# Attention tiles and first DFTs interleaved in another order, with own banks for some keys and one P

**Profiler page.** The page is one execution under the profiler, slowest core; times in us unless marked ns, Lnnn a source line. Parts: engine busy times, 40 slices in busy tenths (PEclk is TensorE's granted clock), DMA queues, the critical chain, the costliest instruction groups (busy, mean ns, idle before and its releaser), DMA issues.

```text
span 937.9 us, 14531 instructions
## 1 busy us (share of the span) xinstructions
PE 914.0 (97%) x5778; PEld 818.4 (87%) x5778; DVE 330.9 (35%) x590; ACT 231.3 (25%) x537; POOL 181.1 (19%) x207
## 2 busy tenths in 40 slices
PE   7889999999999999999999999999999999999998
PEld 6778878889899989899999898889899999999997
DVE  5968796354222222222231224451212122221211
ACT  4866863232111111111111111311111121211110
POOL 1736568484000000000000783000000000000000
PEclk9999999999999999999999999999999999999999
DMA  9999545321100001001003454860010201010000
GB/s 209 223 195 211 154 128 177 107 90 45 52 1 34 35 1 41 28 1 68 1 1 110 129 170 124 275 208 18 1 68 1 67 0 67 0 67 1 34 1 35
DMA packets 109502, 74.45 MB, mean 79 GB/s; under 512 B 71872, under 2 KB 86912, under 8 KB 109444
## 3 DMA queue, kind: packets, MB, share of 16 engines
q1 hardware_dynamic: 105924, 68.84, 26.6%
q0 software_dynamic: 1152, 3.88, 1.2%
q10 hardware_dynamic: 2368, 0.92, 0.5%
HBM read 54.74 MB, written 18.88 MB: 78 GB/s over the span
## 4 chain that ended last, share of the span: by engine, by line
PE 93%; DVE 2%; SPq 2%; DMA 1%; issue 1%; ACT 0%; ACTq 0%; DVEq 0%
PE ps L693 29%; PE ps L695 28%; PE ps L694 28%; PE ps L790 2%; PE ps L762 2%; PE ps L718 2%; DMA k_in<-in_k 1%; PE ps L775 1%; SPq L371 1%; PE ps L738 1%; DVE unl L1361 0%; DVE sc L1249 0%; DVE eo L1277 0%; DVE un L1345 0%; DVE ub L1479 0%
## 5 line engine op out<-in xcount | busy, mean ns | idle before, releaser
L1452 DVE SCALAR_TENSOR_TENSOR hl<-ps,hh 128x384 fp32r<-128x384 f32 x168 | 93.6, 557 | 426.9 <-ACT hh L1165 426.8
L693 PE MATMUL ps<-unh,w1h 128*128 128x384 f32 x672 | 229.3, 341 | 0.7 <-DVE unl L1361 0.5
L695 PE MATMUL ps<-unh,w1l 128*128 128x384 f32 x672 | 226.3, 337 | 0.0
L694 PE MATMUL ps<-unl,w1h 128*128 128x384 f32 x672 | 225.7, 336 | 0.0
L1165 ACT ACTIVATE hh<-ps 128x384 fp32r<-128x384 f32 x168 | 82.7, 492 | 516.6 <-PE ps L695 516.6
L695 PE MATMUL ps<-w2h,hl 128*128 128x512 f32 x504 | 199.3, 395 | 0.0
L694 PE MATMUL ps<-w2l,hh 128*128 128x512 f32 x504 | 198.9, 395 | 0.0
L693 PE MATMUL ps<-w2h,hh 128*128 128x512 f32 x504 | 195.9, 389 | 0.0
L693 PEld LDWEIGHTS ps<-unh,w1h 128*128 128x128 f32 x672 | 126.3, 188 | 7.2 <-issue 1.0
L694 PEld LDWEIGHTS ps<-unl,w1h 128*128 128x128 f32 x672 | 126.3, 188 | 5.0
L695 PEld LDWEIGHTS ps<-unh,w1l 128*128 128x128 f32 x672 | 126.1, 188 | 0.0
(11 more groups left out here) (130 smaller groups left out, 907.5 us busy)
## 6 DMA issues: line engine op xcount, KB each, us to landing
w_raw<-in_moe_w_ch SPq DMA_DIRECT2D x56, 256.0 KB, 3.7
xt<-x_out SPq DMA_DIRECT2D x20, 256.0 KB, 3.7
ub<-u_mid SPq DMA_DIRECT2D x6, 768.0 KB, 4.6
x_out<-ub SPq DMA_DIRECT2D x6, 768.0 KB, 3.6
q_in<-in_q SPq DMA_DIRECT2D x16, 256.0 KB, 5.4
v_in<-in_v SPq DMA_DIRECT2D x16, 256.0 KB, 4.8
yd<-x_out SPq DMA_DIRECT2D x16, 256.0 KB, 4.8
u_out<-yd SPq DMA_DIRECT2D x16, 256.0 KB, 3.1
```

The source lines that it names most:

```text
L693: mm(out_, lhs[0], rhs[0], start=first, stop=False)
L694: mm(out_, lhs[0], rhs[1], start=False, stop=False)
L695: return mm(out_, lhs[1], rhs[0], start=False, stop=last)
L1452: nc.vector.scalar_tensor_tensor(hl_[:, j % 2, :], ps[:, j % 2, 0:BLK], 0.0, hh_[:, j % 2, :].bitcast(F32), ALU.max, ALU.subtract)\
```

**Timings so far.**

| | before |
|---|---|
| median of 3 runs | 939.36 us (939.11 to 941.93) |
| profiled execution: time, span | 939.74 us, 937.9 us |
| granted TensorE clock, mean | 0.998 |
| TensorE busy | 914.0 us (97%) |
| VectorE busy | 330.9 us (35%) |
| ScalarE busy | 231.3 us (25%) |
| GpSimd busy | 181.1 us (19%) |

**Computes.**

```python
def _attn_ref(q, k, v):
    scores = scale * np.matmul(q, k.transpose(0, 1, 3, 2))
    mask = (rel >= 0) & (rel < 64)
    scores = np.where(mask, scores, -1000000000.0)
    scores = scores - np.max(scores, axis=-1, keepdims=True)
    attn = np.exp(scores)
    attn = attn / (np.sum(attn, axis=-1, keepdims=True) + 1e-09)
    return np.matmul(attn, v).astype(np.float32)

def _moe_ref(x, w_ch1, w_ch2):
    X = np.fft.fft(x, axis=1)
    X = np.fft.fft(X, axis=2)
    mixed = np.real(X).astype(np.float32)
    u = x + mixed
    ...
```

**Modification.** It reorders, per engine:

- K_APART 9 to 11 and P_APART 6 to 7: keys of tiles 9 and 10 go to bank 5, P of tile 6 to banks 6 and 7. Copies of the keys of tiles 7 and 8 go from VectorE to ScalarE (`K_SHARED`).
- TensorE: seq of batch 0, unit 0, from tile 6 to tile 7, behind the last copy of those keys; in batches 2 and 3 `channels` steps 1 and 2 stand ahead of the transposes of P.
- VectorE: `combine` ahead of the mask; in batch 1 the odd sum and the low parts of eo stand behind mask and maximum. The low part of eo's end goes from the fifth tile of a batch to the first tile of the next one.
- ScalarE: in tile 6 the high part of eo behind the exponentials; y's first unit in tile 7.
- GpSimd: the first fold of the end, and one split of the channel table, earlier.

```diff
--- before.py
+++ after.py
@@ -319,9 +319,10 @@
         def v_loaded(eng, b, t):
             eng.wait_ge(v_set[t], 16 * (V_DIRECT[t] * (b + 1) + len(V_HALVES[t]) * max(b + 1 - V_COPIED, 0)))
 
-        K_APART = 9
-
-        P_APART = 6
+        K_APART = 11
+        K_SHARED = 7
+
+        P_APART = 7
 
         def p_bank(n):
             return 6 if n < P_APART else 0
@@ -606,15 +607,22 @@
                 pool.dma_start(ch_raw[:, c, :], dft_ch_d[:, c, :]).then_inc(ch_in[c], 16)
 
             for t in range(NT):
+                if t == NT - 1:
+                    for c in range(FT):
+                        load_ch(c)
+                    pool.dma_start(mirror[:, :, :], mirror_d).then_inc(mirror_set, 16)
+                    fold_end(0)
+                    pool.wait_ge(end_folded, 1)
                 copy_v(t)
                 if 1 <= t < 1 + KT:
                     load_seq(t - 1)
                 if t >= 2:
                     pool.wait_ge(seq_in[t - 2], 16)
                     split(seq_raw[:, t - 2, :, :], seqh[:, t - 2, :, :], seql[:, t - 2, :, :], tables_ready)
-            for c in range(FT):
-                load_ch(c)
-            pool.dma_start(mirror[:, :, :], mirror_d).then_inc(mirror_set, 16)
+            def split_ch(c):
+                pool.wait_ge(ch_in[c], 16)
+                split(ch_raw[:, c, :], chh[:, c, :], chl[:, c, :], tables_ready)
+
             for n in range(TILES):
                 b, t = divmod(n, NT)
                 if t == 0 and b >= 1:
@@ -636,12 +644,14 @@
                 if t in (2, 3) and b == 3:
                     split_w2(t - 2, 0)
                 if t == 4:
-                    fold_end(b)
+                    if b >= 1:
+                        fold_end(b)
                     even(b, 1)
+                if n == NT - 1:
+                    split_ch(0)
                 if n == NT:
-                    for c in range(FT):
-                        pool.wait_ge(ch_in[c], 16)
-                        split(ch_raw[:, c, :], chh[:, c, :], chl[:, c, :], tables_ready)
+                    for c in range(1, FT):
+                        split_ch(c)
                     pool.wait_ge(mirror_set, 16)
             add_dft(LAST - 1, 0)
             even(LAST, 0)
@@ -858,17 +868,20 @@
                     flip(mC, 0, 0, 0, bank=2, banks=2)
                     flip(mC, 0, 0, 1, bank=7, banks=2)
                 if t == 2 and b >= 1:
+                    if b == 1:
+                        pe.wait_ge(k_copied, K_APART)
+                        seq(0, 0)
                     seq(b - 1, 1)
                 if t == 3 and b >= 1:
                     seq(b - 1, 3)
-                transpose_probs(n)
-                if n + 4 < TILES:
-                    transpose_qk(n + 4, 1)
                 if t == 0 and b >= 2:
                     channels(b - 2, 1)
                 if t == 1 and b >= 2:
                     channels(b - 2, 2)
-                if t == 1 and b >= 1:
+                transpose_probs(n)
+                if n + 4 < TILES:
+                    transpose_qk(n + 4, 1)
+                if t == 1 and b >= 2:
                     seq(b - 1, 0)
                 if t == 2 and b >= 1:
                     seq(b - 1, 2)
@@ -1091,13 +1104,15 @@
                 if n + 4 < TILES:
                     copy_q(n + 4)
                 copy_probs(n)
-                if K_APART <= n + 4 < TILES:
+                if K_SHARED <= n + 4 < TILES:
                     copy_k(n + 4)
                 if t == 2 and b >= 1:
+                    if b == 1:
+                        y_high(0, 0)
                     y_high(b - 1, 1)
                 if t == 3 and b >= 1:
                     y_high(b - 1, 3)
-                if t == 1 and b >= 1:
+                if t == 1 and b >= 2:
                     eo_high(b - 1, 0)
                 if n == TILES - 2:
                     y_high(b - 1, 4)
@@ -1108,7 +1123,9 @@
                     eo_high(b - 1, 1)
                 if t == 1 and b >= 2:
                     z_sine(b - 2, 2)
-                if t == 1 and b >= 1:
+                if t == 1 and b == 1:
+                    eo_high(0, 0)
+                if t == 1 and b >= 2:
                     y_high(b - 1, 0)
                 if n == TILES - 4:
                     deviation(0, 0)
@@ -1369,39 +1386,43 @@
             copy_k(2)
             for n in range(TILES - 1):
                 b, t = divmod(n, NT)
-                if t == 2 and b >= 2:
-                    combine(b - 2, 2)
+                if t < KT and b >= 2:
+                    combine(b - 2, t)
                 masked(n + 1)
-                if t < 2 and b >= 2:
-                    combine(b - 2, t)
                 if n == 0:
                     copy_k(3)
+                if n == NT + 2:
+                    eo_low(0, 0)
                 maximum(n + 1)
-                if t == 2 and b >= 1:
+                if t == 2 and b >= 2:
                     y_low(b - 1, 0)
                 if t == 3 and b >= 1:
                     y_low(b - 1, 2)
                 if t == 4 and b >= 1:
                     y_low(b - 1, 4)
-                if t == 1 and b >= 1:
+                if t == 1 and b >= 2:
                     eo_low(b - 1, 1)
                     eo_low(b - 1, 0)
+                if t == 1 and b == 1:
+                    odd(0, 0)
                 if n >= 1:
                     normalise(n - 1)
-                if n + 4 < K_APART:
+                if n + 4 < K_SHARED:
                     copy_k(n + 4)
+                if t == 0 and b >= 2:
+                    odd(b - 1, 0)
                 if t == 0 and b >= 1:
-                    odd(b - 1, 0)
-                    if b == 1:
-                        eo_low(0, 2)
+                    eo_low(b - 1, 2)
+                if t == 1 and b == 1:
+                    eo_low(0, 1)
+                if t == 2 and b == 1:
+                    y_low(0, 0)
                 if t == 2 and b >= 1:
                     y_low(b - 1, 1)
                 if t == 3 and b >= 1:
                     y_low(b - 1, 3)
                 if t == 4:
                     odd(b, 1)
-                    if b >= 1:
-                        eo_low(b, 2)
                 if n == TILES - 5:
                     prepare(0, 0, 0)
                     prepare(0, 0, 1)
```

**Estimate beforehand.** TensorE was taken to bound the kernel (914.0 of 937.9 us busy), so only waits could change. Terms of -3.3 and +3.2 us summed near zero; leaning to a 0.8 us gain gave 938.6 us, between 934.6 and 942.0.

**After the run.** New time over old: 1.0023, so close to no change.

The change made the kernel slower by a little: 940.88 us median (939.62 to 944.2, 22 runs) against 939.08 us (937.18 to 941.93, 22 runs) before; the ratio is 1.0023, 95% interval 1.0013 to 1.0032. That is inside the forecast range, on the other side of the kernel before. The profiled execution took 939.71 us with a span of 937.9 us, the same span as the one before. That the two are equal does not say that the kernels are: the profile before holds a stretch at a lower clock, the one after none (mean granted clock 0.998 and 1.000). The page after has the same work, so the change moved waits and not busy time.

A forecast was written before the change was run, and what follows sets the result against it.

The forecast's parts named there:

- 3.3 us won in tiles 5 to 8: Tiles 5 to 8, by shorter TensorE waits: P of tile 7 comes out about 3.3 us sooner.
- 3.2 us lost in batches 2 and 3: Batches 2 and 3: 1.9 us lost over tiles 10 and 11, and 1.3 over 15 and 16.
- within 0.3%: Whole kernel: time within 0.3% of before, chance 0.45; faster by more 0.34, slower 0.21.
- the later chain: Batches 2 and 3: late sine delays combine, channel products, P of tile 11 (about 2.3 us) and eo's parts; +3.2 us altogether.
- the less sure half: The chain in batches 2 and 3, +3.2 us, said to leave out slack; hence a lean to a 0.8 us gain.
- those for the mask and for bank 2: TensorE waits in reach: 2.2 us where P of tile 6 waits for the next mask, 1.4 us for bank 2.
- 1.4 and 1.8 us won: Tiles 5 to 8: bank 2's 1.4 us wait removed; about 1.8 of 2.2 us gone at P of tile 6.
- 0.6 lost by copies of keys on ScalarE: Tiles 5 to 8: key copies on ScalarE delay its exponentials by 0.6 us.
- 1.7 only moved: Wait for eo's low part, 1.7 us: seq of unit 0, a tile later, waits again for some 1.7 us.

**Why the prediction was wrong.**

The forecast was 938.6 us, a gain of under 1 us most likely, from 3.3 us won in tiles 5 to 8 and 3.2 us lost in batches 2 and 3. The measured ratio is 1.0023, about 2 us slower. The time lies in the stated range, and the outcome (within 0.3%) is the one that was held most likely; the direction was wrong.

**The main cause: the part in batches 2 and 3 costs about 3 us, and the gain of tiles 5 to 8 doesn't reach the end, because the wait for a store takes it.** Alone, the part in batches 2 and 3 made the kernel slower (943.3 us against 940.08, ratio 1.004; tiles 10, 11, 15 and 16 took 2.8 us longer in the traces, and the mean clock of its runs was lower too, 0.9956 against 0.9971), and the part in tiles 5 to 8 alone changed nothing (940.01 us, ratio 1.000): TensorE waited 2.3 us for the store, and then its clock fell.

**Right: the later chain.** The prediction said that channel products ahead of the transposes of P (the exponentials) win 0.85 us in tile 10 and lose more behind it: the sine copy slips behind later exponentials, the next channel products wait for the combine, P of tile 11 is copied 2.3 us later, and the low part of eo reaches seq late; 1.9 us for tiles 10 and 11, 1.3 for 15 and 16. The traces show 1.7 (16.86 against 15.13) and 1.1 (16.79 against 15.66), P of tile 11 transposed 2.1 us later, and 1.46 us of TensorE's time waiting for that low part. With channel products and combine of the second tile put back, tiles 10 and 11 took 15.05 us again. With the store issued sooner and the new order of tiles 5 to 8 in both, this part made 4.4 us (941.31 against 936.88), and 3.0 in the runs whose mean clock was 0.999 or more. Calling this "the less sure half" and taking 0.8 us off for slack was the wrong way round: the slack was in the other half.

**The step that failed: the term of 3.3 us won in tiles 5 to 8. It was about twice what the order wins there, and it was taken to the end of the kernel.** The single waits came out as said (those for the mask and for bank 2 went, and the first part of the sequence DFT waited 1.4 us for eo's low part, 1.7 forecast), with one of 0.7 us for a division that the prediction did not have. But the pieces that the prediction names (1.4 and 1.8 us won, 0.6 lost by copies of keys on ScalarE, 1.7 only moved) make 2.6 and not 3.3, and that the two profiles differ by 3.8 us at tile 10 is luck:

- The time ahead was carried through tile 12 without asking what else is due there. There the attention output goes into a buffer whose store to memory stands in SyncE's queue behind bulk loads. That store was issued at 84.14 to 84.35 us before, after the change and with tiles 5 to 8 alone, though TensorE had gained 3.8 us. In the trace of tiles 5 to 8 alone VectorE waited 4.1 us for it and TensorE 2.3, and then the clock fell to 0.50 for a while. With 1 MB of weights loaded behind the store instead of before it, the store was issued at 81.96 us, TensorE's wait went, and the same order ran in 936.88 us (ratio 0.9964), while the kernel before with the same load moved stayed at 939.97 (0.9989, interval 0.9972 to 1.0007).
- Part of the 3.8 us was never the order's to win. In the one profile before, TensorE ran at a granted clock of 0.50 around 55 us, and tiles 5 to 9 took 36.23 us. A kernel with the same order in these tiles whose clock did not fall took 33.94, the new order 32.35. So 1.6 us are the order. Counted from the kernel's start it is ahead by less, since the kernels with the new order reached tile 5 later: without a fall they came to tile 10 at 70.12 to 71.38 us in four traces, the old order at 70.90 in one. The rest of the 3.9 us is the slow stretch (about 1.7, an estimate from its clock) and longer waits in that one execution. Shorter waits may well keep the clock up more often, which is not shown: with tiles 5 to 8 alone and the load moved, 8 of 12 runs had a mean clock of 0.999 or more, with the load alone moved 3 of 12, and of the kernel before beside them 1 of 29.

**What the sum should have been.** Without the slow stretch the kernel before would come to tile 12 about 2.3 us sooner than in its profile (36.23 - 33.94) and would wait for the store as well; this is worked out, and the nearest trace bears it out: with batches 2 and 3 alone changed, where tiles 5 to 9 ran in the old order and the clock stayed up, VectorE waited 1.4 us for the store, though tiles 10 and 11 had taken 1.7 us longer by then. So tiles 5 to 8 count for little, and under the same wait goes most of the 1.7 us of tiles 10 and 11: TensorE's wait behind that store is 2.3 us with tiles 5 to 8 alone and 0.6 us with the whole change. What is left for certain are the 1.1 us of tiles 15 and 16, which lie behind the store, and whatever the clock adds. Measured were 1.2 to 3.0 us by the interval (0.13% to 0.32% of 939). About 1 us of the middle value is not placed by any row: the traces are of single executions, and the mean clock of the runs with the change (0.9975) and of the kernel before in a later series (0.9971) doesn't tell them apart.

**What stays open.** With only the first tile of batches 2 and 3 in the new order the kernel still took 942.75 us (ratio 1.0034), where 935.5 to 937 had been expected. Its tiles 15 and 16 took 17.37 us, with 2.4 us of waiting for a mask that stood behind other work of VectorE, and then a fall of the clock to half. So how much of the loss the second tile alone makes in time, and how much the later low part of the end has to do with it in tile 16, is shown by the trace of tiles 10 and 11 and not by a measured time.

**What to carry to other kernels.**

A gain in one stage lasts only as far as the next thing that doesn't come sooner with it: list what the next tiles wait for on every queue, and look for an event that nearly coincides with its need (here a store that landed when the division wanted it). When filler work is put ahead of a step, follow what that step feeds: here moving 2 us of channel products ahead of the transposes filled one gap and opened two, because the filler itself waits for a late result. And before a stretch of one profile is priced, look at its granted clock: another execution need not have that slow stretch, and the change will seem to win it back.

**What the runs showed of the hardware.**

- TensorE's clock fell to half for some microseconds in stretches that differ from run to run, after waits of 1.4 to 3.2 us, and not after all of them: tiles 5 to 9 in the old order ran at 1.00 throughout in one trace and fell to 0.50 in two others, and a wait of 1.4 to 1.5 us before the last part of the sequence DFT of tile 11 was followed by a fall in one trace of three. Over 20 runs of the kernel before in one series the mean granted clock went from 0.994 to 1.000. The Trainium skill, in "TensorE: Matmul & The Clock Gate", Part 1, says of the start of a kernel that the number of matmuls at the lower clock differs between runs of the same kernel; the traces here show the like in its middle.
- Transfers are issued on SyncE in the program's order, so 1 MB of weights ahead of a store delayed its issue: without them it came at 81.96 us instead of 84.35, 82.38 instead of 84.18 and 82.87 instead of 84.14, in three pairs of traces. The Trainium skill, in "DMA: Bandwidth & Descriptors", section "Queues, rings and completion order", says that each DMA engine takes a ring's descriptors in ring order; the traces show the issue only, and not that order.
